# First MoE's tiles one slot later in the attention units; the gate in the first slot of the odd unit, in the bank of the state

### What is the reference?

```python
# attention, B=4, H=8, S=768, D=48
S_re, S_im = ar * S_re - ai * S_im + k_t v_t, ar * S_im + ai * S_re
y[:, :, t] = einsum('bhd,bhde->bhe', q[:, :, t], S_re)
# first MoE: x is [3072, 384], w_in [384, 2048], w_out [2048, 384]
h = x @ w_in
g = where(h >= 1, h, where(h <= -1, 0, (h + 1) ** 2 / 4))
x2 = g @ w_out
# second MoE: 8 experts, w1 [384, 1024], w2 [1024, 384]
P = sinkhorn(exp(x2 @ w_gate - max))      # 8 iterations
out = sum_e P[:, e] * (relu(x2 @ w1[e]) @ w2[e])
```

### What was edited?

Each tile of the first MoE moves one slot later (`t` is `4 * (u - 2) + s - 1` in slot `s` of unit `u`), so unit 2 has none in its first slot and one more slot follows unit 23. `x2_hi` and `x2_lo` move behind `y_out` and `state_add`. The gate's matmuls stand in slot 0 of the odd unit, behind `mm_in`, and write `att[2]` in place of `att[1]`; they wait for `state_add` of the unit before, and step 2, not step 1, waits for `gate_out`.

```diff
@@ ScalarE, unit(u)
-                t = 4 * (u - 2)
-                if moe:
-                    if t:
-                        g_hi(t - 1)
+                t = 4 * (u - 2) - 1
+                if u > 2:
+                    g_hi(t - 1)
                     g_sq(t)
...
                 stacks(u, 1)
-                if even and u >= 4:
-                    x2_hi(u // 2 - 2)
...
                 y_out(u)
+                if even and u >= 4:
+                    x2_hi(u // 2 - 2)
@@ VectorE
-                                  att[1][:, 0:2 * 2 * E].rearrange("p (b x e) -> p b e x", b=2, x=2), AX.X, ALU.add)\
+                                  att[2][:, 0:2 * 2 * E].rearrange("p (b x e) -> p b e x", b=2, x=2), AX.X, ALU.add)\
...
-                t = 4 * (u - 2)
+                t = 4 * (u - 2) - 1
...
-                if even and u >= 4:
-                    x2_lo(u // 2 - 2)
                 masked(u)
...
                 state_add(u)
+                if even and u >= 4:
+                    x2_lo(u // 2 - 2)
@@ TensorE, att_step(u, i)
                 if i == 2:
                     pe.wait_ge(dve_ev, d + 2)
+                    if u % 2 and u >= 5:
+                        pe.wait_ge(lg_done, u // 2 - 1)
@@ TensorE, the units and what follows them
                 for s in range(4):
-                    t = 4 * (u - 2) + s
+                    t = 4 * (u - 2) + s - 1
                     for i in STEPS_AT[2 * s]:
                         att_step(u, i)
                     if t >= 0:
                         mm_in(t)
+                    if s == 0 and u % 2 and u >= 5:
+                        pe.wait_ge(dve_ev, (u - 1) * DVE_EV + 7)
+                        gate(u // 2 - 2)
                     for i in STEPS_AT[2 * s + 1]:
-                        if i == 1 and u % 2 and u >= 5:
-                            pe.wait_ge(lg_done, u // 2 - 1)
                         att_step(u, i)
                     if t >= LAG:
                         mm_out(t - LAG)
-                if u % 2 == 0 and u >= 4:
-                    pe.wait_ge(act_ev, u * ACT_EV + 5)
-                    gate(u // 2 - 2)
-            for m in range(TILES):
+            for m in range(-1, TILES):
```

More of the change, by code:

```diff
@@ L594, in unit @@
                     first_hi(6 * u, 6 * u + 3)
+                if u > 2:
+                    g_hi(t)
                 if moe:
-                    g_hi(t)
                     g_sq(t + 1)
@@ L649, in _ @@
                     x2_hi(GROUPS - 2)
-                expert_hi(0, 0, 3 * m, 3 * m + 3)
+                if m >= 0:
+                    expert_hi(0, 0, 3 * m, 3 * m + 3)
             g_hi(GROUPS * TILES - 1)
@@ L869, in unit @@
                 scans = not even and more
-                if moe and t:
+                if u > 2:
                     g_lo(t - 1)
@@ L881, in unit @@
                 by_qk(u, 1)
+                if u > 2:
+                    g_lo(t)
                 if moe:
-                    g_lo(t)
                     g_max(t + 1)
@@ L1146, in gate @@
                     for n in range(KT):
-                        pe.matmul(att[1][:, o:o + 2 * E], x2h_s[:, n, tok], wgc[:, n], start=n == 0, stop=False)
-                        mm = pe.matmul(att[1][:, o:o + E], x2l_s[:, n, tok], wgc[:, n, 0:E], start=False,
+                        pe.matmul(att[2][:, o:o + 2 * E], x2h_s[:, n, tok], wgc[:, n], start=n == 0, stop=False)
+                        mm = pe.matmul(att[2][:, o:o + E], x2l_s[:, n, tok], wgc[:, n, 0:E], start=False,
                                        stop=n == KT - 1)
```

### Where does the old version spend its time?

One profiled execution on the slowest core, in us unless ns is written; L12 is line 12 of the kernel. 1 busy time (PEld: TensorE's weight loads), 2 busy tenths in 40 slices (PEclk: granted clock), 3 DMA queues, 4 the chain that ended last, 5 costly groups with the idle time before them and its releaser, 6 DMA issues.

```text
span 2429.5 us, 36281 instructions
## 1 busy us (share of the span) xinstructions
PE 2304.1 (95%) x14011; PEld 2147.7 (88%) x14011; DVE 1036.3 (43%) x2073; ACT 763.4 (31%) x1519; POOL 332.4 (14%) x423
## 2 busy tenths in 40 slices
PE   3699999999999999999999999999999999999999
PEld 3699999999999889998999999999999899989998
DVE  7788888888883343222222222222222222222222
ACT  3455555555555421122221222221122211222211
POOL 0000000000001211111111111111111111111100
PEclk9699999999999999999999999999999999999999
DMA  3211111111111411011110111141111111111001
GB/s 103 79 38 46 44 45 44 46 47 47 47 41 43 155 33 29 29 34 36 35 30 28 31 35 35 33 146 30 31 35 36 31 31 29 33 36 35 29 13 27
DMA packets 95411, 106.63 MB, mean 44 GB/s; under 512 B 9448, under 2 KB 89576, under 8 KB 95208
## 3 DMA queue, kind: packets, MB, share of 16 engines
q1 hardware_dynamic: 95208, 103.99, 13.9%
HBM read 89.80 MB, written 14.16 MB: 43 GB/s over the span
## 4 chain that ended last, share of the span: by engine, by line
PE 83%; DVE 8%; ACT 6%; issue 2%; DMA 0%; POOL 0%; ACTq 0%; DVEq 0%; SPq 0%
PE bank L1105 14%; PE bank L1106 14%; PE bank L1107 14%; PE bank L1224 11%; PE bank L1226 11%; PE bank L1225 11%; PE bank L1092 2%; PE bank L1091 2%; PE bank L1096 1%; PE bank L1086 1%; ACT ubuf L564 1%; ACT ubuf L566 1%; ACT ubuf L562 1%; PE bank L1081 1%; DVE an L707 1%
## 5 line engine op out<-in xcount | busy, mean ns | idle before, releaser
L660 ACT ACTIVATE h_h<-bank 128x512 fp32r<-128x512 f32 x384 | 229.8, 598 | 1246.4 <-PE bank L1107 1236.5
L1224 PE MATMUL bank<-w_h,h_h 128*128 128x384 f32 x1536 | 516.5, 336 | 0.0
L1226 PE MATMUL bank<-w_h,h_l 128*128 128x384 f32 x1536 | 516.3, 336 | 0.0
L1225 PE MATMUL bank<-w_l,h_h 128*128 128x384 f32 x1536 | 516.2, 336 | 0.0
L961 DVE SCALAR_TENSOR_TENSOR h_l<-bank,h_h 128x512 fp32r<-128x512 f32 x384 | 264.6, 691 | 519.6 <-ACT h_h L660 519.2
L490 POOL TENSOR_TENSOR w_l<-stage,w_h 128x256 fp32r<-128x256 f32 x384 | 286.2, 747 | 1287.5 <-ACT w_h L642 1287.3
L1105 PE MATMUL bank<-x2h,w_h 128*128 128x512 f32 x1152 | 451.6, 392 | 2.6 <-issue 2.3
L1106 PE MATMUL bank<-x2l,w_h 128*128 128x512 f32 x1152 | 451.9, 392 | 0.0
L1107 PE MATMUL bank<-x2h,w_l 128*128 128x512 f32 x1152 | 448.9, 390 | 0.0
L974 DVE SCALAR_TENSOR_TENSOR acc<-bank,prob,acc 128x384 f32<-128x384 f32 x168 | 103.8, 618 | 578.9 <-PE bank L1226 578.9
L1224 PEld LDWEIGHTS bank<-w_h,h_h 128*128 128x128 f32 x1536 | 288.1, 188 | 1.9
(11 more groups left out here) (134 smaller groups left out, 2767.3 us busy)
## 6 DMA issues: line engine op xcount, KB each, us to landing
stage<-w_ SPq DMA_DIRECT2D x384, 128.0 KB, 2.1
qb<-q_in_ SPq DMA_DIRECT2D x24, 192.0 KB
kb<-k_in_ SPq DMA_DIRECT2D x24, 192.0 KB
vb<-v_in_ SPq DMA_DIRECT2D x24, 192.0 KB
x_hi<-x2h_s SPq DMA_DIRECT2D x36, 128.0 KB, 1.9
x_lo<-x2l_s SPq DMA_DIRECT2D x36, 128.0 KB, 1.8
x2h<-x_hi SPq DMA_DIRECT2D x6, 768.0 KB, 8.2
x2l<-x_lo SPq DMA_DIRECT2D x6, 768.0 KB, 9.7
```

Source lines behind the costliest of these rows:

```text
L660: act.activation(h_h[:, f], hc[f % 3][:], ACT.Relu).then_inc(hh_done, 1)
L1224: pe.matmul(dst, h_h[:, f, t_], w2s[slot][0][:, f], start=f == 0, stop=False)
L1225: pe.matmul(dst, h_h[:, f, t_], w2s[slot][1][:, f], start=False, stop=False)
L1226: mm = pe.matmul(dst, h_l[:, f, t_], w2s[slot][0][:, f], start=False, stop=f == NF2 - 1)
```

### How long did it take before?

| What | Value |
|---|---|
| Median of three runs | 2432.05 us (2428.37 to 2432.89) |
| The profiled execution | 2431.31 us, its span 2429.5 us |
| PE busy | 2304.1 us (95%) |
| DVE busy | 1036.3 us (43%) |
| ACT busy | 763.4 us (31%) |
| 200 to 300 us, in the units: PE, DVE, ACT busy | 92.80, 84.16, 56.15 us |
| 1000 to 1500 us, in the experts: PE, DVE, ACT busy | 498.66, 119.90, 107.88 us |

### Faster or slower?

Run time went down by 0.84%.

| | Before | After |
|---|---|---|
| Median of four runs | 2430.58 us | 2410.32 us (2405.58 to 2414.24) |
| Ratio of the runs | | 0.9916, 95% interval 0.9895 to 0.9937 |
| Span of the profiled execution | 2429.5 us | 2403.8 us |
| The experts' first matmul | 820.48 us | 794.35 us |

The kernel is 20.3 us faster by the medians.

What follows compares the result with a forecast made beforehand. The prediction took TensorE to set the pace in the attention units, with two waits on VectorE per pair of units. Its terms summed as 2432 - 14 - 2 + 1 = 2417 us, range 2407 to 2427.

Steps and rivals of the forecast that it cites:

- The main cause: Odd units, logits wait before step 1: step 2 starts near 443.1, not 444.60; 1.5 us a unit, about 14 us.
- The wait for x_lo: Start of even units, 19.8 us in all: at most 0.6 us gained at step 2, lost again at step 8.
- The x2_lo term: Even units: taking x2_lo out of the way of VectorE's masking gives 0.2 us a unit, 2 us in all.
- The ends: Unit 2 saves about 3 us of an mm_in; the tail's extra slot costs 4.2 us; together 1 us lost.
- The strongest way to a slower kernel: VectorE 84% busy: waits return whole at steps 2 and 8, tail's 4.2 us stays, 2436 us; slower by over 0.2%: 0.05.

### Why was the prediction right, and where it missed?

The forecast was 2417 us, 15 us less than before; the kernel takes 2410.32 us against 2430.58, ratio 0.9916 (0.9895 to 0.9937), 20.3 us less. The main cause was named and sized. Two smaller terms were not: the one for `x2_lo`, and the one for the two ends of the attention stage. Unit times below run from the start of one unit's state sum on VectorE (`state_add`) to the start of the next one's, and are those of one profiled execution a kernel.

**The main cause** is the wait for the gate's logits. TensorE stood up to 2.5 us before step 1 of nine odd units, because the logits lay in step 1's bank and VectorE read them only behind a decay scaling of 3.5 us. With the logits in step 2's bank, TensorE does step 1 and an `mm_out` meanwhile and then waits only about 1 us, for `qt`. The odd units 5 to 21 fell from 31.07 to 29.57 us, 1.5 us each as forecast, 13.5 us in all. With the bank and its wait changed alone the kernel took 2418.87 us against 2432.03, and with VectorE merely reading the logits ahead of the scaling, bank and place untouched, 2418.96 us: the same gain by another way, so it is the held step 1 that cost. The forecast spoke of ten such units and about 14 us, though ten times its 1.5 us are 15. There are nine, as many as the kernel before has waits for the logits between 100 and 900 us (22.1 us in all); unit 23 gained 0.1 us, since no scaling stands in the unit before it. Here the wrong count and the rounding happened to cancel.

**The gate's new place** was given no value, and none was found: the whole change with the gate left at the end of the even unit took 2408.41 us beside a kernel before of 2433.18 us (ratio 0.9904, 0.9881 to 0.9926), with the same unit times. The place with the old bank and wait took 2451.48 us, 19 us more than before.

**The wait for x_lo.** The forecast said that up to 0.6 us of it could be gained at step 2 of the even unit and would be lost again at step 8, whose input `ks` comes at the end of a chain through VectorE and ScalarE. At the boundary looked at, that held to 0.01 us: step 8 begins 20.67 us after the state sum of the unit before, and 20.68 us before the change. With the tiles alone moved, this wait is gone too, and the even units 4 to 20 took 29.72 to 29.79 us, not the 28.5 us that they would take if it had counted in full. So a wait of 19.8 us in all was removed and bought, by the timeline, nothing by itself. No run removed it without also moving the `mm_out` of the next paragraph.

**The x2_lo term was too small, and its mechanism was not the one named.** The forecast had it that taking `x2_lo` out of the way of VectorE's masking gives 0.2 us a unit: the even units 4 to 22 gained 0.42 to 0.53 us each, 4.8 us in all and not 2. The masking was not what TensorE waited for: in the kernel before it ended 0.4 us before step 10 took its result. What was freed was the start of the `mm_out` behind step 8, which opened a new group and waited for `x2_lo`; with the tiles one slot later the group's last tile stands there, which does not need it. The forecast's 0.2 us is the size of the idle time on that row, 0.23 us. But the profile models the end of a matmul group: the 16 matmuls of steps 8 and 9 are drawn 2.05 us long, while the next group follows 1.81 us after their start when it waits for nothing. Before the change it followed after 2.27 us; the difference, 0.46 us, is the cost of the wait.

**The ends came out with the other sign.** Forecast: 3 us won in unit 2, 4.2 us lost in the tail (the tiles left after unit 23), 1 us lost. Measured: unit 2 won 3.65 us, and the way from unit 23 to the experts grew by 2.64 us, so 1.0 us won. With the tiles alone moved, unit 2 was the same within 0.01 us, and the tail's part took 55.49 us; in all kernels whose tiles stood where they did, it took 52.36 to 53.85 us, and with them moved 55.49 to 56.15 us. The tail's slot cost less than its matmuls in part because waits went as TensorE came later: the 0.82 us for `x_lo` at the tail's start, and 0.34 of 0.87 us for `g_lo` near its end.

**The strongest way to a slower kernel** was that VectorE, 84% busy, would give every wait back. It gave back those of the even unit, not those of the odd one, where it had 2.0 us of slack before the state sum; after the change 1.1 us of that is left.

**What no step of the prediction had** is TensorE's clock. The two profiled spans differ by 25.7 us, but 4.9 us of that is unit 1, which the change does not touch, at a granted clock of 0.54 in one profile and 0.73 in the other from 60 to 90 us, and 1.4 us is one odd unit of the kernel before. Between units 4 and 23 the profiles of the whole change and of its variant without the place show no fall of the clock. With the gate part alone there were seven (bank and place), seven (bank alone) and six (VectorE's order alone), each 0.5 to 1.5 us, all in even units whose `x_lo` wait of 1.9 us still stood; with the tiles alone moved there were three, all in odd units whose logits wait still stood. So removing both waits may also keep the clock up. This is not shown: the two profiles without a fall are of the fastest of four executions each (2405.58 and 2404.71 us, mean granted clock 0.992), the others had 0.986 to 0.991 and took up to 2414.24 us, and the parts' gains, 12.9 and 5.8 us, miss the whole's 20.3 us by less than the intervals.

The Trainium skill, "TensorE: Matmul & The Clock Gate", section "HAM oscillation — how this bites in real kernels", describes a related pattern: waits for DMA between short bursts of matmuls put the array back to half its clock, and the next burst starts cold. The profiles agree in part: with the gate's place alone changed, 6.8 us in which TensorE was busy for 4.21 us, with a wait of 2.59 us for VectorE at their end, were followed by 7.2 us at a granted clock of 0.59. But the wait alone is not enough: in the kernel before, only one of nine such waits of about 2.5 us was followed by a fall. The Trainium skill, "Perfetto Trace Analysis", section "Optimization Strategy", tells the reader to take the gaps of the limiting engine and find the semaphore and the instruction behind each. Done here, it names two candidates, of 22.1 and 19.8 us. One was worth 13.5 us and the other, by the timeline, nothing; following the chain to the next waits told them apart.

### What carries over to other kernels?

Before removing a wait, look for the next thing that the waiting engine needs from the same slow engine, and take the gain as the difference of the two: 1.5 of 2.5 us here in one place, none of 1.9 us in another. Where an in-order engine reads a small result late, either move the read ahead of its long work or put the result in a bank that is needed later; here both did the same. Where ends are modelled, size a wait by the distance between starts with and without it (0.46 us here), rather than by the idle time on the row (0.23 us).

### What did the hardware show that was not expected?

Twelve small matmuls moved by one slot, with TensorE's waits those of before within about 0.2 us each, made the kernel 19 us slower (2451.48 against 2432.03 us): gate, transposes and a wait of 2.6 us came to lie together, and in eight of nine odd units the granted clock fell to 0.90 or 0.95 over the unit, which then took 32.4 to 33.7 us in place of 31.1. In the same place but without that wait (bank changed as well) no odd unit lost clock. And the same unit 1, with the same code, took 24.36 us in some profiles and 28.79 to 29.27 us in others, at a granted clock of 0.72 to 0.74 or 0.54 to 0.57 from 60 to 90 us; that difference is a quarter of the gain of this change, so two profiled spans are compared only after a table by unit.
